# Attention pairs on one core: one pair's whole weighted sum of V between score tiles 1 and 2, on column halves, with new orders on all engines

## The diff under test

`mix` computes the shared slice as two matmuls on column halves as well. Its four slices of a pair now run together, between scores 1 and scores 2. Every engine's order in a step is written anew: TensorE's is tile 2's transposes, turn Q, scores 0, scores 1, the mix, scores 2, tile 3's transposes, turn K, turn_rows, tile 0's transposes, scores 3, tile 1's transposes, route. GpSimd takes the roots of a pair one step ahead of the scaling by them, and SyncE asks for Q and K ahead of V. The steps of the first pair are in a function of their own, and the pair before the last one's mix comes whole after the last pair's tile 3.

```diff
--- before.py
+++ after.py
@@ -431,8 +431,8 @@
 
             sp.wait_ge(fixed, 6)
             for n in range(-2, PAIRS):
-                load_v(0, n + 1)
                 load_qk(0, n + 4)
+                load_v(0, n)
                 write_x(n - 2)
                 first_weights(n - 4)
                 weight_corners(n)
@@ -462,7 +462,7 @@
                         x = raw[:, s, i, :, :].rearrange("p h x -> p (h x)")
                         nc.gpsimd.tensor_tensor(sq[:, s, i, :], x, x, ALU.mult).then_inc(squared, 1)
 
-            def over_rms(it, n):
+            def roots(it, n):
 
                 if there(it, n):
                     p, s = 2 * it + n, n % 2
@@ -475,6 +475,11 @@
                         pool.wait_ge(pool_step, 2 * p - 3)
                         nc.gpsimd.tensor_tensor(rstd[:, s, :], rstd[:, s, :], power[:, :], ALU.pow).then_inc(pool_step, 1)
                         pool.wait_ge(pool_step, 2 * p - 2)
+
+            def over_rms(it, n):
+
+                if there(it, n):
+                    p, s = 2 * it + n, n % 2
                     if there(it, n - 2):
                         pool.wait_ge(k_turned, p - 1)
                     over_rms_of(nc.gpsimd, s, 0)
@@ -502,9 +507,15 @@
                         last_weight_sums(nc, c, pool, 4 * step + 2)
 
             def step(it, n):
-                x_squares(it, n - 3)
-                if n != -2:
-                    over_rms(it, n + 2)
+                if isinstance(it, int) and n == -1:
+                    roots(it, 1)
+                    over_rms(it, 1)
+                    squares(it, 2)
+                elif n != -2:
+                    if not isinstance(it, int) or n != 0:
+                        over_rms(it, n + 1)
+                    x_squares(it, n - 4)
+                    roots(it, n + 2)
                     squares(it, n + 3)
                 weight_quarters(it, n)
 
@@ -551,6 +562,7 @@
             over_rms_of(nc.gpsimd, 0, 1).then_inc(first_normed[1], 1)
             pipeline(step, -2, PAIRS, pool, {-2: emb_norm, 1: lambda: constants(nc, c, r, pool), 21: logits_early,
                                             22: shift_early})
+            x_squares(0, PAIRS - 3)
             pool.wait_ge(r.ssq_e, 1)
             chain(nc.gpsimd.tensor_tensor(r.norm[:, 0:EARLY], r.ssq[:, 0:EARLY], r.half[:, 0:EARLY], ALU.pow))
             nc.gpsimd.tensor_scalar(r.norm[:, 0:EARLY], r.norm[:, 0:EARLY], 1e-6, None, ALU.add).then_inc(r.norm_e, 1)
@@ -673,19 +685,22 @@
                     return
                 row_max(it, n, 0)
                 row_max(it, n, 1)
+                pair_squares(it, n - 4)
                 low(it, n + 1, 0, QL, QH, q_lo, q_hi)
+                if isinstance(it, int) and n == 1:
+                    sums(it, 3, 0)
+                    sums(it, 3, 1)
+                if n > -1:
+                    sums(it, n + 3, 0)
+                    sums(it, n + 3, 1)
                 b_copy(it, n - 1, 3)
-                if n > -1:
-                    sums(it, n + 2, 0)
-                    sums(it, n + 2, 1)
+                row_max(it, n, 2)
                 low(it, n + 1, 1, KL, KH, k_lo, k_hi)
-                row_max(it, n, 2)
+                row_max(it, n, 3)
+                b_copy(it, n, 1)
+                logits(it, n - 2)
+                over_den(it, n - 1)
                 x_rows_out(it, n - 2)
-                row_max(it, n, 3)
-                logits(it, n - 2)
-                b_copy(it, n, 1)
-                over_den(it, n - 1)
-                pair_squares(it, n - 3)
 
             def emb_scale():
 
@@ -796,6 +811,7 @@
 
             def finish():
 
+                pair_squares(0, PAIRS - 3)
                 pair_squares(0, PAIRS - 2)
                 x_rows_out(0, PAIRS - 1)
                 logits(0, PAIRS - 1)
@@ -920,14 +936,14 @@
                 if isinstance(it, int) and n == 0:
                     first_exps()
                     return
+                high(it, n + 1, 0, QH, q_hi, q_turned)
                 a_copy(it, n - 1, 2)
                 b_copy(it, n - 1, 2)
-                high(it, n + 1, 0, QH, q_hi, q_turned)
                 exp(it, n, 0)
+                exp(it, n, 1)
+                out_T(it, n - 2)
                 a_copy(it, n - 1, 3)
-                exp(it, n, 1)
                 high(it, n + 1, 1, KH, k_hi, k_turned)
-                out_T(it, n - 2)
                 a_copy(it, n, 0)
                 b_copy(it, n, 0)
                 exp(it, n, 2)
@@ -1107,14 +1123,14 @@
                     else:
                         pe.wait_ge(enT_ready, 2)
                 bank = mix_bank(it, n)
-                if i < A_SLICES:
-                    for h in range(2):
-                        at = (h * (A_SLICES + 1) + i) * P
-                        nc.tensor.matmul(bank[h * D:(h + 1) * D, 0:S], V[:, s, h, i, :], PT[:, s, :, at:at + P],
-                                         start=(i == 0), stop=False)
-                else:
-                    nc.tensor.matmul(bank[:, 0:S], V_both[:, s, :], PT[:, s, :, SPLIT_AT:SPLIT_AT + P],
-                                     start=False, stop=True).then_inc(mixed, 1)
+                for h in range(2):
+                    own = i < A_SLICES
+                    at = (h * (A_SLICES + 1) + i) * P if own else SPLIT_AT
+                    values = V[:, s, h, i, :] if own else V_both[:, s, h * D:(h + 1) * D]
+                    last = nc.tensor.matmul(bank[h * D:(h + 1) * D, 0:S], values, PT[:, s, :, at:at + P],
+                                            start=(i == 0), stop=(i == A_SLICES))
+                if i == A_SLICES:
+                    last.then_inc(mixed, 1)
 
             def turn_rows(it, n):
 
@@ -1154,34 +1170,41 @@
                                                c.ident[0:E, 0:E])
                 last.then_inc(emb_turned, 1)
 
+            def opening():
+                keep_busy(tpb, 12)
+                scores(0, 0, 0)
+                scores(0, 0, 1)
+                keep_busy(tpb, 8)
+                turn(0, 1, 0)
+                turn_probs(0, 0, 0)
+                scores(0, 0, 2)
+                scores(0, 0, 3)
+                keep_busy(av, 7)
+                turn(0, 1, 1)
+                turn_probs(0, 0, 1)
+
             def step(it, n):
                 if isinstance(it, int) and n == 0:
-                    keep_busy(tpb, 12)
+                    opening()
+                    return
+                turn_probs(it, n - 1, 2)
+                turn(it, n + 1, 0)
                 scores(it, n, 0)
                 if isinstance(it, int) and n == 1:
-                    keep_busy(tqk, 7)
+                    pe.wait_ge(enT_ready, 2)
+                    keep_busy(av, 7)
                 scores(it, n, 1)
-                if isinstance(it, int) and n == 0:
-                    keep_busy(tpb, 8)
-                turn_probs(it, n - 1, 2)
-                turn(it, n + 1, 0)
+                for i in range(NT):
+                    mix(it, n - 2, i)
+                scores(it, n, 2)
                 turn_probs(it, n - 1, 3)
-                mix(it, n - 2, 2)
-                mix(it, n - 2, 3)
-                opening = isinstance(it, int) and n == 0
-                if not opening:
-                    turn(it, n + 1, 1)
+                turn(it, n + 1, 1)
+                turn_rows(it, n - 2)
                 turn_probs(it, n, 0)
-                scores(it, n, 2)
                 scores(it, n, 3)
-                if opening:
-                    keep_busy(av, 7)
-                    turn(it, n + 1, 1)
-                turn_rows(it, n - 2)
+                turn_probs(it, n, 1)
                 route(it, n - 2)
-                turn_probs(it, n, 1)
-                mix(it, n - 1, 0)
-                mix(it, n - 1, 1)
+
             def count(OH, rest, tot, W, done):
 
                 oh = OH[:, :, :].rearrange("p e i -> p (e i)")
@@ -1221,8 +1244,8 @@
             turn_probs(0, last, 2)
             count_early()
             turn_probs(0, last, 3)
-            mix(0, last - 1, 2)
-            mix(0, last - 1, 3)
+            for i in range(NT):
+                mix(0, last - 1, i)
             turn_rows(0, last - 1)
             pe.wait_ge(r.ranked_e, 1)
             route(0, last - 1)
```

## The program it belongs to

```python
def _attn_ref(q, k, v, g_q, g_k):          # batch 4, heads 12, seq 448, head_dim 64
    q_n, k_n = rmsnorm(q, g_q), rmsnorm(k, g_k)
    scores = scale * np.matmul(q_n, k_n.transpose(0, 1, 3, 2))
    scores = scores - np.max(scores, axis=-1, keepdims=True)
    attn = np.exp(scores)
    attn = attn / (np.sum(attn, axis=-1, keepdims=True) + 1e-09)
    return np.matmul(attn, v)

def reference(...):
    x = attn_out.transpose(0, 2, 1, 3).reshape(1792, 768)
    x = _moe_ref(x, expert_emb, tau, w1, w2)           # 8 experts, top 1, 768 -> 1024 -> 768
    return _moe2_ref(x, w_gate, w_val, w_out)          # gated, 768 -> 1536 -> 768
```

## Baseline

| what | value |
|---|---|
| median of 3 runs | 1117.48 us |
| profiled execution, its own time | 1120.0 us |
| its span | 1118.5 us |
| TensorE (PE) busy over the span | 1096.7 us, 98% |
| VectorE (DVE), ScalarE (ACT), GpSimd (POOL) busy | 765.7, 602.1, 361.5 us |
| PE idle before an instruction for a semaphore, 30 to 280 us | 1.2 us in 3 waits |
| scores and their reductions in the trace | 12.3 to 285.6 us |

### Profiler output for the unedited kernel

How to read it: one execution, slowest core, us unless ns; L and a number is a source line. 1 busy time by engine, 2 the same in 40 slices (tenths; PEclk the granted TensorE clock), 3 DMA queues, 4 the chain that set the end, 5 groups by cost and what they waited for, 6 DMA issues and landing times. The chain is left out here.

```text
span 1118.5 us, 21900 instructions
## 1 busy us (share of the span) xinstructions
PE 1096.7 (98%) x7248; PEld 972.8 (87%) x7249; DVE 765.7 (68%) x1410; ACT 602.1 (54%) x1445; POOL 361.5 (32%) x361
## 2 busy tenths in 40 slices
PE   8999999999899999999999999999999999999997
PEld 7666666666599999999999899999999999999997
DVE  7788888887775556565557875575579674673762
ACT  6878787887755556564556742341344443441431
POOL 6988889887421011001105012010002002000002
PEclk9999999999999999999999999999999999999999
DMA  5466756653267767777677441331331334331312
GB/s 128 109 180 180 196 146 163 164 149 97 70 170 202 194 185 192 193 201 192 189 190 178 116 118 50 107 113 51 106 102 42 115 103 149 113 100 52 110 38 98
DMA packets 241187, 149.65 MB, mean 134 GB/s; under 512 B 56606, under 2 KB 236958, under 8 KB 241126
## 3 DMA queue, kind: packets, MB, share of 16 engines
q1 hardware_dynamic: 236646, 133.80, 44.4%
q0 software_dynamic: 3568, 14.82, 4.4%
q10 hardware_dynamic: 912, 0.23, 0.1%
HBM read 128.29 MB, written 20.53 MB: 133 GB/s over the span
## 5 line engine op out<-in xcount | busy, mean ns | idle before, releaser
L2198 PE MATMUL qb<-BH,l_WH 128*128 128x448 f32 x504 | 185.5, 368 | 0.0
L2199 PE MATMUL qb<-BL,l_WH 128*128 128x448 f32 x504 | 185.2, 368 | 0.0
L2200 PE MATMUL qb<-BH,l_WL 128*128 128x448 f32 x504 | 185.2, 368 | 0.0
L1903 ACT ACTIVATE l_WH<-stream 128x384 fp32r<-128x384 f32 x209 | 100.9, 515 | 127.6 <-PE ob L2221 102.4
L2139 POOL TENSOR_TENSOR quads<-quads 128x448 f32<-128x448 f32 x24 | 30.6, 1277 | 382.3 <-DVE quads L2007 382.3
L2007 DVE TENSOR_TENSOR quads<-qb,quads 128x448 f32<-128x448 f32 x168 | 100.0, 619 | 67.9 <-PE qb L2200 67.8
L2003 DVE TENSOR_TENSOR l_WL<-stream,l_WH 128x384 fp32r<-128x384 f32 x209 | 121.2, 598 | 20.4 <-ACT l_WH L1903 20.4
L877 ACT ACTIVATE PR<-sc,negmax 112x448 f32<-112x448 f32 x192 | 120.6, 640 | 19.1 <-DVE negmax L586 18.4
L1737 PE MATMUL yb<-HH,W2H 128*128 128x256 f32 (+1 forms) x384 | 112.9, 294 | 0.4 <-DVE W2L L1677 0.4
L2219 PE MATMUL ob<-l_WH,GH 128*128 128x384 f32 x336 | 112.5, 335 | 0.4 <-DVE Y L2087 0.4
L1737 PE MATMUL hb<-XH,W1H 128*128 128x256 f32 (+1 forms) x384 | 110.7, 288 | 2.0 <-issue 1.1
(11 more groups left out here) (282 smaller groups left out, 2521.1 us busy)
## 6 DMA issues: line engine op xcount, KB each, us to landing
raw<-in_moe_w_dram SPq DMA_DIRECT2D x68, 384.0 KB, 4.9
stream<-in_moe_w_dram SPq DMA_DIRECT2D x48, 512.0 KB, 4.6
stream<-w_sums SPq DMA_DIRECT2D x92, 192.0 KB, 2.4
w_sums<-Sb SPq DMA_DIRECT2D x12, 768.0 KB, 6.1
stream<-in_moe_w_out_dram SPq DMA_DIRECT2D x48, 192.0 KB, 2.4
stream<-in_moe_w_val_dram SPq DMA_DIRECT2D x36, 192.0 KB, 2.7
stream<-in_moe_w_gate_dram SPq DMA_DIRECT2D x33, 192.0 KB, 2.5
raw<-in_q_dram SPq DMA_DIRECT2D x24, 224.0 KB, 3.1
```

Source lines behind the costliest of these rows:

```text
L2198: nc.tensor.matmul(bank, wh, bh, start=(k == 0), stop=False)
L2199: nc.tensor.matmul(bank, wh, bl, start=False, stop=False)
L2200: mm = nc.tensor.matmul(bank, wl, bh, start=False, stop=(k == 2))
```

## A guess before measuring

TensorE was taken as the bound in the steady part of attention; -0.25 us a step over 21 steps gave -5 us, plus 1 us at the end, together -4 us: 1113.5 us, range 1109 to 1119.5.

## On the chip

The edit cost 2.4% of the run time.

The changed kernel takes 1143.38 us (median of 5 runs, 1141.33 to 1150.96) against 1117.48 us before: a ratio of 1.0237, with a 95% interval of 1.0214 to 1.026. It is 25.9 us slower. The execution that was profiled is the slowest of its five, 1150.96 us, with a span of 1149.5 us.

What follows compares the result with a forecast made beforehand.

Steps and rivals of the forecast that it cites:

- TensorE is the bound in the steady part: Steady part of attention: TensorE busy 50.00 of 50 us, so shortening its sequence from 11.45 us a step moves the end.
- the mix -0.24: Mix in each step: four slices in one run take about 3.25 us instead of 3.40 in two, -0.15 us.
- the transposes of tiles 3 and 1: Each step: tile 3's 0.95 and tile 1's 0.90 us against 0.72 undisturbed; -0.3 us of these taken back.
- the scores in three runs: Each step: scores in three runs instead of two, +0.2 us, less 0.1 as two ends meet the mix.
- A new wait for ScalarE: Each step: tile 2's transposes come 2.2 us after tile 0's, ScalarE needs about 2.45 us first; +0.1 us on average.
- The sum is 0.25 us times 21 steps: Attention as a whole: the step terms sum to -0.25 us, over 21 steps -5 us.
- The strongest way to the other side: Three single chains have less room: steps wait 0.3 us longer, grow to 11.5 us, kernel 1120 us; slower by over 0.2%: 0.20.
- At the end, +1 us: End of attention: the mix no longer fills TensorE's wait for the last exponentials, +1 us.
- The two matmuls on column halves: Shared slice of the mix: the extra matmul should cost nothing, as halves run side by side.

## Review

### Why the prediction was wrong

The prediction was 1113.5 us, 4 us faster, with a range of 1109 to 1119.5; it came out 25.9 us slower. The main cause is GpSimd in the opening. The change lets it square the next pair and make four weight sums (6 us together) ahead of scaling pair 2, which TensorE now wants earlier than before. TensorE stands 6.5 us for it, and then another 6.3 us for a copy that VectorE makes only behind the next thing it needs from GpSimd. The first three pairs lose 18.0 us, of which 14.5 go when GpSimd's order of before, with the reductions of VectorE that hang on it, is put back (the kernel then takes 1127.3 us), and 8.3 when that one scaling alone is put first (1134.4 us).

Point by point:

- **TensorE is the bound in the steady part, and its sequence gets 0.25 us shorter a step.** Right. The step fell from 11.45 to 11.18 us, by 0.27. The terms: the mix -0.24 (forecast -0.15); the transposes of tiles 3 and 1 with route behind one of them -0.26 (forecast -0.3 for the two); the scores in three runs +0.17 (forecast +0.2 less 0.1); the transposes of Q and K +0.08, those of the rows of X -0.05 and those of tiles 2 and 0 +0.03, which I had not counted. The Trainium skill, "TensorEngine Tiling (Array Packing)", Key Properties, says that a change of tiling mode drains TensorE; the trace agrees, with about 0.1 us at each end of a run of scores (0.30 and 0.31 us from one pair of matmuls to the next there, 0.20 inside).
- **A new wait for ScalarE, +0.1 us a step.** It did not come: the ordinary step shows no such wait, and tile 2's transposes take 0.74 us where they took 0.72.
- **The sum is 0.25 us times 21 steps.** This is the step that failed. It priced the change by an ordinary step and gave the opening no term at all, where the opening cost 18.0 us. The middle did not bring the 5 us either: from pair 3 to pair 23 the 20 steps took 230.1 us against 229.7, as two places lost 2.6 us each. An order in which GpSimd's roots run a step ahead of the scaling has to be filled first, and GpSimd, busy 42.88 of 50 us in the steady part and, in the opening of the kernel before, from 13.1 to 39 us with one pause of 0.8 us, had nothing to fill it with. The diff showed it: at step 0 GpSimd's new list was roots, squares, weight sums, and the scaling stood in step 1. Durations from the profile of the kernel before (1.04 us for each operation on Q or K, 1.0 for each of four weight sums) would have given a wait of about 6 us for pair 2.
- **The strongest way to the other side, a step 0.3 us too long for lack of room on GpSimd and VectorE, 1120 us.** The right engines and the right chains (GpSimd's scaling just ahead of the transposes of Q, VectorE's sums ahead of its copy of tile 3), but spread over all steps. The lack of room showed in few places and there in microseconds: 6.53 and 6.26 us in the opening, 0.95 and 1.0 us at two places in the middle, where a late load of K met it.
- **No term for TensorE's clock behind a wait.** The forecast counted a wait by its length alone. With TensorE kept working through the two long waits of the opening, its clock stayed at 1.00 instead of 0.83 over the first 60 us, and the kernel was 18.7 us above the kernel before instead of 25.9: 4.8 us of the opening's 18.0 were the price of the lower clock, not of the waits. In the middle, a wait of 0.95 us was followed by a step without any wait that took 12.75 us instead of 11.2. The Trainium skill, "TensorE: Matmul & The Clock Gate", part 1, says that the array's clock has two levels, 2.4 GHz when busy and 1.2 GHz after idleness; the trace agrees: from one two matmuls of the scores to the next it was 0.20 us in full clock and 0.37 to 0.38 us from 132.2 to 133.4 us.
- **At the end, +1 us as the mix no longer fills TensorE's wait for the last exponentials.** The place was right and the term too small and for another reason. Attention's end lost 4.0 us. The wait in the last tile's transposes was 0.3 us; the last pair's scores ended 0.8 us later in their step. Then VectorE waited 2.97 us for GpSimd's squares of the second last pair, ahead of the choice of experts that TensorE waits for, which made TensorE's next work 1.9 us later; another 1.3 us were lost up to the gather, with TensorE's clock at 0.50 from 320 to 325 us. With GpSimd's order of before and the reductions that hang on it, these 3.1 us were gone.

Two more things came out of runs with a part of the change. The two matmuls on column halves are no cause of what attention loses: alone in the kernel before they shorten a step by 0.07 us. That kernel was 2.6 us slower as a whole, with the loss behind the first gather, in code that was not changed, and why is open. And TensorE's new order is not innocent: with GpSimd's old order under it, 3.6 us of the opening remain, and TensorE waits 5.6 us in 10 places from 60 to 280 us. It now takes a pair's Q 0.5 us ahead of the scores, and took it 2.1 us behind their start before. The new orders of ScalarE and SyncE were put back in no run, so their share in these 3.6 us and in the late loads of K is not known. GpSimd's order and TensorE's belong together in the steady part, and neither version of GpSimd's serves both the opening and the steady part.

Open is what the experts lose in the profiled execution (8.6 us between gather and end, with waits of 3.3 and 2.7 us in the experts); the four other executions were 7 to 10 us shorter and have no trace. Not tried: an opening in which the weight sums of GpSimd's first steps (3.9 us each time) are left for later.

### What to carry to other kernels

Price a new order of a software pipeline three times: in an ordinary step, in the steps that fill it and in those that drain it. A producer that is moved one stage further ahead has to reach that lead before the loop begins, and that costs time of its own; write its first steps as a list with durations and compare with when the bound engine asks. When a wait is taken away and the next one grows by as much, it was a shadow; look for the engine whose row of work has no gaps, and shorten or reorder that. And count an idle stretch of TensorE by more than its length, since the work behind it may run at half clock.

### What the runs showed of the hardware that was not expected

- A wait of 0.95 us was followed by a granted clock of 0.57 over 132 to 136 us, and yet ten waits of up to 1.0 us in the run with GpSimd's old order left the clock at 1.00 from 40 to 280 us. So the length of a wait does not tell by itself whether the clock falls; what does was not found out.
- Four float32 slices on column halves, 448 columns each, take 3.16 us in one run, 0.79 a slice, and the shared slice costs the same 0.85 us as one matmul over all columns or as two on halves, where something else follows it: two halves side by side take the time of one whole.
- A load of K of 224 KB, asked for at 115.7 us, landed 7.3 us later, where such loads of K land in 4.4 us in the median and those of Q in 3.2. Weights, their sums and V were asked for within 6 us on both sides of it. That contention for the queues is the reason is an inference from this order; it was not tried.
